# Weight pieces regrouped by the step that reads them, and a written-out time for every step, in a fused attention and two-layer kernel

### What does this kernel compute?

```python
scores = q k^T / 8, masked by blocks of 64 (block causal), per head   # 4 x 8 heads, 576 x 64
attn   = softmax(scores) v                                            # -> x: 2304 tokens x 512
h = x @ w_in                                                          # 512 -> 1024
solu = h * softmax(h)
ln = (solu - mean) / sqrt(var + 1e-6) * g_ln
y = ln @ w_out                                                        # 1024 -> 512
h = y @ w_in2                                                         # 512 -> 2048
out = (h * tanh(softplus(h))) @ w_out2                                # Mish, 2048 -> 512
```

### What was edited?

The pieces of the two `w_in` matrices are cut otherwise. A piece of the first now holds what one `solu_in` step reads (half of the inner dimension, 512 columns), and a piece of the second holds what the two `mish_in` steps of one `n` read. PE waits for one piece ahead of each of the first four `solu_in`, for two pieces ahead of each half of the first `solu_out`, and for one piece ahead of each pair of `mish_in`. `solu_out` goes over all four column chunks with the first half of the inner dimension, then with the second. A fifth buffer for arriving pieces is added (`own_raw`), POOL splits pieces 20 to 23 in place of 16 to 19, and the first `q_low` moves from POOL to DVE (`q_first`). The formula for the nominal times is gone: `TIMES` gives each of the steps, of 47 kinds, a time of its own. No arithmetic of the result is changed.

```diff
-SPLIT_BY_ACT_DVE = (*range(16), 20, 21, 22, 23)
-SPLIT_BY_POOL = (16, 17, 18, 19)
+SPLIT_BY_ACT_DVE = tuple(range(20))
+SPLIT_BY_POOL = (20, 21, 22, 23)
-ROOMS = ((0, 3, 6, 9, 12), (1, 4, 7, 10, 14), (2, 5, 8, 11, 13), (16, 17, 18, 19, 15), (20,), (21,), (22,), (23,))
+ROOMS = ((0, 5, 10), (1, 6, 11), (2, 7, 12), (3, 8, 13), (15,), (16,), (17, 20, 22), (19, 21, 23), (4, 9, 14, 18))
...
+TIMES = {
+    "score": (620, 647, 908, 1046, 1427, 1470, 1727, 1772, 2440, 2943, 3366, 3830, 4729, 5404, 5732, 6756, 9438,
...
+PLAN = [(kind, *of) for _, kind, of in sorted(((t, kind, of) for kind, steps in STEPS.items()
+                                                 for t, of in zip(TIMES[kind], steps)), key=lambda x: x[0])]
...
+        own_raw = sb("own_raw", [P, PIECE], F32)
...
         def w1i(part, c, half):
-            return (WH, WL)[part][:, c, 512 * half:512 * half + 512]
+            return (WH, WL)[part][:, 2 * half + c // 2, 512 * (c % 2):512 * (c % 2) + 512]
...
             load_w(1)
             load_q(1)
             load_w(2)
+            load_w(3)
             sp.dma_start(gsc[:], g_ln).then_inc(g_in, 16)
+            load_w(4)
             load_k(0)
             load_v(0)
             load_k(1)
             load_v(1)
-            load_w(16)
...
             pool.wait_ge(const_dve, 1)
-            q_low(0)
...
+                if r < 0 and t == 0:
+                    pe.wait_ge(w_lo_done, w_parts(2 * half + j))
                 if j == 0:
                     if r < 0:
-                        if t == 0 and half == 0:
-                            pe.wait_ge(w_lo_done, w_parts(N_W1I - 1))
-                        elif half == 0:
+                        if t == 1 and half == 0:
                             pe.wait_ge(pT_lo_done, EARLY)
...
             def solu_out(r, c, part):
-                if c == 0 and part == 0:
-                    pe.wait_ge(ln_lo, 2 * TPG * (r + 2))
-                    if r < 0:
-                        pe.wait_ge(w_lo_done, w_parts(N_W1I + N_W1O - 1))
+                if part == 0 and c % 2 == 0:
+                    pe.wait_ge(ln_lo, 2 * TPG * (r + 2) - (c == 0))
+                if r < 0 and c == 0:
+                    pe.wait_ge(w_lo_done, w_parts(N_W1I + 2 * part + 1))
...
-                    if r < 0 and n in (0, 4):
-                        pe.wait_ge(w_lo_done, w_parts(N_W1I + N_W1O + N_W2I // 2 + n - 1))
+                    if r < 0:
+                        pe.wait_ge(w_lo_done, w_parts(N_W1I + N_W1O + n))
...
+            def q_first():
+                dve.wait_ge(q_hi_done, 1)
+                dve.tensor_tensor(q_lo[:, 0], q_raw[:, 0], q_hi[:, 0], ALU.subtract).then_inc(q_lo_done, 1)
```

More of the change, by code:

```diff
@@ L146 @@
 N_MI = F2C // 2
[L147 to L174, removed]
@@ L294 @@
-PLAN = [x[1:] for x in sorted(attention_steps() + weight_steps() + [x for r in range(-1, GROUPS) for x in layer_steps(r)],
-                              key=lambda x: x[0])]
+N_ALL = range(UNITS)
+N_TILES = range(5 * BATCH)
+N_PAIRS = range(PAIRS * BATCH)
+N_PIECES = range(PIECES)
+ROUNDS = range(-1, GROUPS - 1)
+TILES_OF_GROUPS = [(r, t) for r in ROUNDS for t in range(TPG)]
+HALVES_OF_TILES = [(r, t, half) for r, t in TILES_OF_GROUPS for half in range(2)]
+PAIRS_OF_CHUNKS = [(r, pair) for r in ROUNDS for pair in range(2)]
@@ new lines @@
+MISH_PARTS = [(r, n) for r in ROUNDS for n in range(N_MI)]
+TURNS = [(u, rnd) for u in N_ALL for rnd in range(ROUNDS_OF[place(u)[1]])]
+STEPS = {
+    "score": [(u,) for u in N_ALL],
+    "max": [(u,) for u in N_ALL],
+    "exp": [(u, i) for u in N_ALL for i in range(len(blocks_of(place(u)[1])))],
+    "invert": [(u,) for u in N_ALL],
+    "norm": [(u,) for u in N_ALL],
+    "pad": [(u,) for u in N_ALL if u % 4 < 2],
+    "turn": TURNS,
+    "high": TURNS,
+    "low": TURNS,
+    "value": [(u,) for u in N_ALL],
+    "x_high": [(a,) for a in N_TILES],
+    "x_low": [(a,) for a in N_TILES],
+    "load_q": [(a,) for a in N_TILES if a >= 2],
+    "q_first": [()],
+    "q_high": [(a,) for a in N_TILES if a >= 1],
+    "q_low": [(a,) for a in N_TILES if a >= 1],
+    "k_first": [(0,), (1,)],
+    "v_first": [(0,), (1,)],
+    "load_k": [(n,) for n in N_PAIRS if n >= 2],
+    "load_v": [(n,) for n in N_PAIRS if n >= 2],
+    "k_split": [(n,) for n in N_PAIRS],
+    "v_split": [(n,) for n in N_PAIRS],
+    "g_scale": [()],
+    "load_w": [(piece,) for piece in N_PIECES if piece >= 5],
+    "w_high": [(piece,) for piece in SPLIT_BY_ACT_DVE],
+    "w_low": [(piece,) for piece in SPLIT_BY_ACT_DVE],
+    "w2_split": [(piece,) for piece in SPLIT_BY_POOL],
+    "solu_in": [(r, t, half, j) for r, t, half in HALVES_OF_TILES for j in range(2)],
+    "h1_max": TILES_OF_GROUPS,
+    "softmax_exp": TILES_OF_GROUPS,
+    "weigh": TILES_OF_GROUPS,
+    "squares": TILES_OF_GROUPS,
+    "variance": TILES_OF_GROUPS,
+    "root": TILES_OF_GROUPS,
+    "norm_ln": TILES_OF_GROUPS,
+    "turn_ln": HALVES_OF_TILES,
+    "ln_high": HALVES_OF_TILES,
+    "ln_low": HALVES_OF_TILES,
+    "solu_out": [(r, c, part) for r in ROUNDS for part in range(2) for c in range(DMC)],
+    "x2_high": PAIRS_OF_CHUNKS,
+    "x2_low": PAIRS_OF_CHUNKS,
+    "table": [(r, of) for r in ROUNDS for of in (MISH_SET, EXP_SET)][:-1],
+    "mish_in": [(r, n, j) for r, n in MISH_PARTS for j in range(2)],
+    "mish": MISH_PARTS,
+    "g_high": MISH_PARTS,
+    "g_low": MISH_PARTS,
+    "mish_out": [(r, i, part) for r in range(GROUPS) for i in range(TPG) for part in range(N_MI)],
+    "copy_out": [(r, i) for r in range(GROUPS) for i in range(TPG)],
+}
@@ L501, in _ @@
                     load_v(*of)
-                if kind == "load_w" and of[0] not in (0, 1, 2, 16):
+                if kind == "load_w" and of[0] >= 5:
                     load_w(*of)
```

209 lines of the change are left out of this document (88 added, 121 removed), and 102 rows, old and new, of the table TIMES.

### What did one profiled run look like?

One profiled execution on the slowest core, in us unless ns is written; L12 is line 12 of the kernel. 1 busy time (PEld: TensorE's weight loads), 2 busy tenths in 40 slices (PEclk: granted clock), 3 DMA queues, 4 the chain that ended last, 5 costly groups with the idle time before them and its releaser, 6 DMA issues.

```text
span 771.5 us, 16378 instructions
## 1 busy us (share of the span) xinstructions
PE 745.0 (97%) x6880; PEld 502.9 (65%) x6880; DVE 365.6 (47%) x776; ACT 373.2 (48%) x822; POOL 158.6 (21%) x258
## 2 busy tenths in 40 slices
PE   3879999999999999999999999999999999999998
PEld 2436875678467855776577756784678457865773
DVE  5888668442654348333644277225432563334120
ACT  5676766444554455344635454354444553443240
POOL 5663501620111012510121013501120111000000
PEclk9978999999999999999999999999999999999999
DMA  8355501200200001102000002100000000000000
GB/s 315 107 166 168 176 1 45 59 9 15 71 19 15 1 30 60 31 2 82 14 15 2 28 1 75 31 15 8 15 1 3 14 14 2 2 15 14 1 14 27
DMA packets 16120, 32.50 MB, mean 42 GB/s; under 512 B 1968, under 2 KB 5552, under 8 KB 16048
## 3 DMA queue, kind: packets, MB, share of 16 engines
q1 hardware_dynamic: 16048, 31.47, 12.5%
HBM read 26.74 MB, written 4.72 MB: 41 GB/s over the span
## 4 chain that ended last, share of the span: by engine, by line
PE 91%; DVE 4%; POOL 2%; DMA 1%; ACT 1%; issue 0%; SPq 0%; ACTq 0%
PE banks L734 25%; PE banks L715 24%; PE banks L672 12%; PE banks L696 11%; PE banks L623 6%; PE banks L609 6%; PE banks L648 5%; PE banks L685 2%; DVE WL L816 1%; DMA w_raw<-w 1%; DVE pT_lo L796 1%; POOL WL L557 1%; DVE nmax L784 1%; POOL prob L522 0%; POOL w_raw L553 0%
## 5 line engine op out<-in xcount | busy, mean ns | idle before, releaser
L522 POOL TENSOR_SCALAR prob<-prob,rinv 128x64 f32<-128x64 f32 (+8 forms) x144 | 76.5, 543 | 481.0 <-DVE rinv L790 481.0
L715 PE MATMUL banks<-x2T_hi,WH 128*128 128x256 f16 x576 | 157.2, 273 | 0.0
L715 PE MATMUL banks<-x2T_lo,WH 128*128 128x256 f16 x576 | 157.1, 273 | 0.0
L715 PE MATMUL banks<-x2T_hi,WL 128*128 128x256 f16 x576 | 157.1, 273 | 0.0
L796 DVE TENSOR_TENSOR pT_lo<-banks,pT_hi 128x512 f16<-128x512 f32 (+2 forms) x128 | 73.0, 572 | 137.5 <-ACT pT_hi L944 136.6
L944 ACT ACTIVATE pT_hi<-banks 128x512 f16<-128x512 f32 (+2 forms) x128 | 64.2, 501 | 122.8 <-PE banks L623 121.9
L734 PE MATMUL banks<-WH,gT_hi 128*128 128x512 f16 x288 | 109.5, 380 | 0.0
L734 PE MATMUL banks<-WL,gT_hi 128*128 128x512 f16 x288 | 109.2, 379 | 0.0
L734 PE MATMUL banks<-WH,gT_lo 128*128 128x512 f16 x288 | 109.2, 379 | 0.0
L934 ACT ACTIVATE prob<-banks,nmax 128x64 f32<-128x64 f32 (+8 forms) x144 | 74.6, 524 | 62.5 <-DVE nmax L784 60.1
L881 DVE SCALAR_TENSOR_TENSOR gT_lo<-gbuf,gT_hi 128x512 f16<-128x512 f32 x72 | 49.1, 689 | 111.1 <-ACT gT_hi L1017 110.9
(11 more groups left out here) (85 smaller groups left out, 1234.5 us busy)
## 6 DMA issues: line engine op xcount, KB each, us to landing
w_raw<-w SPq DMA_DIRECT2D x20, 512.0 KB, 4.9
out<-osb SPq DMA_DIRECT2D x18, 256.0 KB, 2.0
q_raw<-q SPq DMA_DIRECT2D x16, 256.0 KB, 2.8
k_raw<-k SPq DMA_DIRECT2D x12, 288.0 KB, 3.5
v_raw<-va SPq DMA_DIRECT2D x12, 256.0 KB, 2.6
solu<-w SPq DMA_DIRECT2D x2, 512.0 KB, 6.6
ln_raw<-w SPq DMA_DIRECT2D x2, 512.0 KB, 4.9
k_raw<-k SPq DMA_DIRECT2D x4, 160.0 KB, 6.0
```

The lines of the kernel that those rows point to most:

```text
L522: pool.tensor_scalar(of, of, rinv[:, u % 2, i:i + 1], S_X, ALU.mult, ALU.mult).then_inc(norm_done, 1)
L715: mm = pe.matmul(banks[:, MI_BANK[n % 2], G * j:G * (j + 1)], w2i(b, c, m), (x2T_hi, x2T_lo)[a][:, c], start=(c == 0 and i == 0), stop=(c ...
```

### How long did it take before?

| | us |
|---|---|
| median of 3 runs | 774.12 (772.45 to 775.85) |
| the profiled execution | 773.31 |
| its span, first to last instruction | 771.5 |
| PE busy in the span | 745.0 (97%) |
| DVE, ACT, POOL busy | 365.6, 373.2, 158.6 |

### What did the forecast say?

The kernel was taken as an opening set by DVE and waits, then a long rest set by PE. First `mish_in` at 73.7 plus 681.6 behind it gave 755.3, with 1.8 around it 757 us; range 751 to 765.

### Did it help?

Faster: a run takes 2.3% less time than it did.

The changed kernel takes 756.48 us in the median of 4 runs (755.86 to 757.11), the kernel before 774.99 us in 4 runs beside it (772.45 to 775.92). The ratio is 0.9766, with a 95% interval of 0.9739 to 0.9794: 2.3% faster. Forecast were 757 us in a range of 751 to 765. The profiled execution has a span of 754.2 us, against 771.5 before, so 17.3 us have to be found.

A forecast was written before the change was run, and what follows sets the result against it.

The forecast's parts named there:

- Start, `x_low` at 19.8: Start of the opening: the first `x_low` on DVE starts at about 19.8 us, 27.19 before; bounds 18.5 and 23.1.
- with the splits behind the softmax steps I take 9.8: Opening, third `score` to the first tile's last `value`: 9.8 us, in place of 10.7.
- DVE to the third `ln_low`, 32.0 + 2.6: Opening, `x_low` to `solu_out`: 32.0 us of counted DVE instructions plus 2.6 for remaining disturbances; `solu_out` at 54.4.
- rival 1: Opening runs as its arithmetic, undisturbed and at full clock: `mish_in` at 69, time 752 us; chance 0.12.
- `solu_out` to `mish_in`, 17.9 + 1.4: End of the opening: 17.9 us of PE work plus 1.4 for a low clock; first `mish_in` at 73.7.
- The clock's 1.4 us: At the start of `solu_out`: one step at the lower clock level, +1.4 us, bounds 0 and 4.
- Behind `mish_in`, 681.6: First `mish_in` to the end of the span: 681.6 us, 686.6 before.
- The 4.6 and 0.8 us for switches: Behind the first `mish_in`: 49 fewer switches to 64 columns save 4.6 us, 15 fewer transpositions between `score` and `value` 0.8.
- Rival 2: Opening: DVE and POOL block each other, costing 9.6 us in place of 2.6; time 764 us; chance 0.14.
- Rival 3: Behind the opening: a `value` behind another or a `score` still pays a switch; 5.4 us stay, 762 us; chance 0.08.
- Rival 4: Each of the 32 pairs of `value` waits for the second unit's `low`, 1.1 us each; time 792 us; chance 0.03.
- a wait of PE on low halves of `pT` behind 80 us: Sign that the forecast is wrong: PE waiting for low halves of `pT` later than 80 us.

The follow-up runs named there:

- e9: Changed kernel, with `q_high` 1 and `w_high` 1 on ACT put behind the first `high` instead of ahead of it: 754.58 us, ratio 0.9753.
- e8: Changed kernel plus 16 useless matmuls on PE right ahead of the first layer norm transposition: 755.92 us, ratio 0.9763.
- e13: Changed kernel with the edits of e9, e7 and e8 together: 753.66 us, ratio 0.9740.
- e5: Kernel before, with every even unit's `value` from unit 16 on put right ahead of the next unit's: 770.84 us, ratio 0.9955.
- e7: Changed kernel, with the last piece of the Mish layer's `w_out` split by ACT and DVE instead of POOL: 756.11 us, ratio 0.9769.
- e2: Changed kernel, with one `value` of each pair from unit 15 on moved behind the next full-array step: 769.26 us, ratio 0.9941.
- e3: Changed kernel, but the first `mish_in` tiles wait for low weight parts four pieces at a time, as the kernel before does: 760.37 us, ratio 0.9824.
- e4: Kernel before, with only the first two weight pieces split behind the first units' exponentials and maxima: 776.01 us, ratio 1.0025.
- e4b: Kernel before, with the edit of e4 and `q_high` 1 also put behind the exponentials: 776.40 us, ratio 1.0029.

### Why was the prediction right?

The number was right to 0.5 us, and that is partly luck. By its own steps:

**Start, `x_low` at 19.8: mis-sized, 21.56.** The third `score` came as forecast (9.21 for 8.9). From there to the last `value` of the tile it took 10.7 us, the same as before, where I took 9.8; then 1.6 more to `x_low`, where I took 1.1. The term "with the splits behind the softmax steps I take 9.8" had no row. e9 shows what fills it: on ACT, `w_high` 1 and `q_high` 1 are ahead of the first `high`, and with them behind it the stretch takes 9.1 us (8.86 to 17.98) and `x_low` is at 19.61.

**DVE to the third `ln_low`, 32.0 + 2.6: right, 34.7.** Counting instructions and taking off 0.08 us each worked: DVE is busy for 32.4 us of the stretch. The 2.6 I had given mainly to POOL beside DVE; measured are 2.35 us in which DVE is idle. With the clock kept up (e8, e13) the stretch is 33.9 us and DVE idle for 1.6, so 0.8 of it or more is the clock. Weight pieces were not disturbed there (1203 to 1214 ns). Of the 5.7 us that the stretch is shorter than before, 2.7 are DVE's busy time, 32.36 us for 35.06 (the disturbed halves of 6.16 us are gone from it), and 2.5 us its idle time (to the third `ln_low`, at 67.1 before). No experiment took this part back by itself: that POOL's split, moved away, is what made the difference is argued from the rows. My argument against rival 1, that DVE is never over 92% busy, does not hold: in a window from 30 to 46 us it is busy for 15.45 of 16, and in the trace of before, in the same window, for 15.09.

**`solu_out` to `mish_in`, 17.9 + 1.4: 17.65.** The count was right. The clock's 1.4 us was right in size and in the wrong place: the low level ended at 52.9 us, ahead of `solu_out`, and was paid on DVE's side. That it is missing here and the 1.8 us of the start cancel, which is the luck in the number.

**Behind `mish_in`, 681.6: 680.3.** The 4.6 and 0.8 us for switches are borne out in sign and roughly in size: e5 gained 3.7 us with pairs alone, with waits of its own of 1.9. The count behind the 0.8 was not what it was called: 24 and 9 are the transpositions right ahead of a `value`; those with a `score` ahead of them are 16 before and none after, which gives 0.9. Left out was the cost of leaving a `value` (3.8 us more gained). Called nothing, and wrong, was the wait of PE behind the opening: 2.9 us at 125 and 133 us, from POOL's splits and `q_low` beside DVE (e7 shows it for 1.2 us; the rest is read from the rows). With these the sum is 686.6 - 5.4 + 0.4 - 3.8 + 2.9 = 680.7, measured 680.3. It is a sum made afterwards, and e2 and e5 each leave a part open, so the 1.3 us are explained only to about 1 us.

**The rivals.** Rival 1 (752) asked for no disturbance and a full clock in the opening; e13 comes to it within 2 us, by three more edits. Rival 2, mutual blocking of DVE and POOL, is real, but behind the opening; in the opening its 7 us did not come. Rival 3 is out by the rows of a pair, where the second `value` starts 0.06 us behind the first (311.02 to 311.08), and by e2 and e5. Rival 4 is out by PE's waits: no pair waited for its second `low`; the wait at 125 us is that of a turn. What I had said would be wrong, "a wait of PE on low halves of `pT` behind 80 us", did happen once. The splits of the Mish layer's `w_in` were rightly costed at nothing, and their cover is not thin: 4 us at the tightest piece. It holds only with one wait per piece (e3).

Open is how much of the start's spread between runs comes from when the transfers land. The weights' first arrival was at 8.59 in one profile and 10.0 in another, and no run fixed it. Open too is which part of the order won the 5.7 us from `x_low` to `solu_out`.

### What carries over to other kernels?

When an early step waits for a transfer, list all transfers that land in the same stretch and the steps that need them. Removing one wait in program order can uncover the next, and the work moved out of its shadow lands on the chain elsewhere (e4, e4b: up to 3 us expected, 2 us lost). Where PE is saturated, count what it pays on entering and on leaving a different tile size, and put such work side by side. A step made thin enough to be hidden must also be waited for one piece at a time (e3).
